# Masking the scores on GpSimd instead of VectorE, and a new order for the products of the next tile

## What was changed

The predicated copy of VectorE is replaced by two operations: ScalarE copies all scores from PSUM to `at`, and GpSimd zeroes the masked half of `at` in place. The scores of the next tile now wait for ScalarE's copy instead of the mask. In VectorE's body, `weigh` and `k_products` are moved from ahead of `xl` to behind it, `newton` from the end of the body to between `xl` and `weigh`, and the first of the two `norm` calls from the end to ahead of `xl`. The constant `seen` goes.

```diff
@@ gpsimd, body, after m2 @@
+                if has(m):
+                    apart(pool, (a_evac, m + 1))
+                    nc.gpsimd.affine_select(out=at[:].rearrange("p a n t -> p (a n) t"),
+                                            in_=at[:].rearrange("p a n t -> p (a n) t"),
+                                            compare_op=ALU.is_ge, fill=0.0, base=0,
+                                            pattern=[[0, H], [1, P]], channel_multiplier=-1).then_inc(at_done, 1)
@@ scalar, body, after inverse_squares @@
+                if has(m):
+                    act.wait_ge(a_mm, m + 1)
+                    wait(act, y_mm, m)
+                    nc.scalar.activation(at[:].rearrange("p a n t -> p (a n t)"),
+                                         bank[:, 2:4, :].rearrange("p b x -> p (b x)"), ACT.Copy).then_inc(a_evac, 1)
@@ vector, body @@
-                if has(m):
-                    dve.wait_ge(a_mm, m + 1)
-                    wait(dve, y_mm, m)
-                    dve.wait_ge(const_ready, 11)
-                    V.copy_predicated(at[:].rearrange("p a n t -> p (a n) t"), seen[:].bitcast(U32).unsqueeze(1).to_broadcast([P, H, P]),
-                                      bank[:, 2:4, :].rearrange("p b (n t) -> p (b n) t", t=P)).then_inc(at_done, 1)
...
-                if has(n):
-                    weigh(n)
-                    k_products(n)
                 fill(share - made[0])
+                if b == 0 and prep and c > 0:
+                    norm(2 * c + 2)
                 if has(m):
                     dve.wait_ge(xt_hi, m + 1)
                     wait(dve, h_mm, m)
                     V.tensor_tensor(xl[0:PR].rearrange("p c t -> p (c t)"), bank[0:PR, 7, :],
                                     xh[0:PR].rearrange("p c t -> p (c t)").bitcast(F32), ALU.subtract).then_inc(xt_lo, 1)
+                if b == 3 and prep:
+                    newton(2 * c + 2)
+                    newton(2 * c + 3)
                 if has(n):
+                    weigh(n)
+                    k_products(n)
                     q_products(n)
                 if n == 0:
                     weights_rest(0)
                     weights_rest(1)
-                if b == 3 and prep:
-                    newton(2 * c + 2)
-                    newton(2 * c + 3)
+                    norm(2)
                 if b == 0 and prep:
-                    norm(2 * c + 2)
                     norm(2 * c + 3)
@@ tensor, before the scores @@
-                    wait(pe, at_done, m)
+                    wait(pe, a_evac, m)
```

More of the change, by code:

```diff
@@ L151, in solu_moe_program @@
         causal = m1("causal", [P, P])
-        seen = m1("seen", [P, P])
         nmax = m1("nmax", [P, 2])
@@ L242, in solu_moe_program @@
         a_mm = sem("a_mm")
+        a_evac = sem("a_evac")
         at_done = sem("at_done")
@@ L519, in _ @@
                 nc.gpsimd.memset(md[:, NG], 1.0).then_inc(gaps_ready, 1)
[L520 to L523, removed]
+            pool.wait_ge(const_ready, 7)
             nc.gpsimd.affine_select(out=ident[:], in_=ident[:], compare_op=ALU.not_equal, fill=1.0,
@@ L568, in send_tags @@
                     pool.wait_ge(idle_sent, 16 * 6)
-                apart(pool, (pos_step, 5 * (k_ + 1)), (w_step, 3 * (k_ + 1)), (const_ready, 11))
+                apart(pool, (pos_step, 5 * (k_ + 1)), (w_step, 3 * (k_ + 1)), (const_ready, 9))
                 for e in range(2):
@@ L1300, in split_product @@
                     ins.then_inc(sem_, 1)
-            pe.wait_ge(const_ready, 11)
+            pe.wait_ge(const_ready, 9)
             def body(c, b, n):
```

## The program it belongs to

```python
for t in range(S):                      # S = 768; B = 4, H = 8, D = 48
    ...
    S_re, S_im = (new_re + kv, new_im)  # state: decayed, plus k v^T
    y[:, :, t] = np.einsum('bhd,bhde->bhe', q[:, :, t], S_re)
...
h = x @ w_in                            # x: 3072 x 384, w_in: 384 x 1024
sm = softmax(h); solu = h * sm
ln = (solu - mu) / np.sqrt(var + 1e-06) * g_ln
x = ln @ w_out
...
# top-2 of 8 experts per token, then
h = np.maximum(x[mask] @ w1[e], 0.0)
out[mask] += top2_w[mask, k, None] * (h @ w2[e])
```

## Baseline

| | before |
|---|---|
| median of 3 runs | 1376.61 us |
| the profiled execution's time | 1355.3 us |
| its span | 1353.6 us |
| granted TensorE clock, mean of the span | 0.934 |
| TensorE matmuls busy | 1127.7 us (83%) |
| VectorE busy | 901.2 us (67%) |
| ScalarE busy | 598.1 us (44%) |
| GpSimd busy | 433.8 us (32%) |

### One profiled run, no edit

The page is one execution under the profiler, slowest core; times in us unless marked ns, Lnnn a source line. Parts: engine busy times, 40 slices in busy tenths (PEclk is TensorE's granted clock), DMA queues, the critical chain, the costliest instruction groups (busy, mean ns, idle before and its releaser), DMA issues.

```text
span 1353.6 us, 21821 instructions
## 1 busy us (share of the span) xinstructions
PE 1127.7 (83%) x7864; PEld 979.5 (72%) x7864; DVE 901.2 (67%) x1739; ACT 598.1 (44%) x940; POOL 433.8 (32%) x394
## 2 busy tenths in 40 slices
PE   0016878978987997798999359999999999999996
PEld 0014656756765675576778359999999999999996
DVE  4849658845975885795564357667776667777762
ACT  4331543453364245343333145555555555555551
POOL 3020131133224123230322324444444444444431
PEclk9978988967998998898999669999999999999998
DMA  9320130030022111021120086677767676676650
GB/s 258 102 70 19 33 97 24 24 89 24 24 54 83 25 24 42 24 38 50 27 48 18 13 276 207 219 250 254 241 228 247 238 240 241 234 239 218 228 180 1
DMA packets 85979, 167.50 MB, mean 124 GB/s; under 512 B 18566, under 2 KB 57696, under 8 KB 85872
## 3 DMA queue, kind: packets, MB, share of 16 engines
q1 hardware_dynamic: 72432, 137.71, 32.5%
q0 software_dynamic: 13440, 28.40, 5.9%
HBM read 148.83 MB, written 21.92 MB: 126 GB/s over the span
## 4 chain that ended last, share of the span: by engine, by line
PE 49%; DVE 3%; issue 1%; ACT 1%; DMA 1%; POOL 1%; SPq 0%; POOLq 0%; DVEq 0%; ACTq 0%
PE bank L1298 20%; PE bank L1484 19%; PE bank L1360 3%; PE bank L1324 2%; PE bank L1289 2%; PE bank L1346 1%; PE bank L1399 1%; DVE qp L1017 1%; PE bank L1401 1%; DVE zl L1095 1%; DMA mine<-tags 0%; POOL tags L571 0%; PE bank L1381 0%; DMA xg<-xs,mine 0%; PE bank L1428 0%
## 5 line engine op out<-in xcount | busy, mean ns | idle before, releaser
L1298 PE MATMUL bank<-sxh,w1h 128*128 128x256 f32 x744 | 212.4, 285 | 1.9 <-DVE sxl L1244 1.9
L1298 PE MATMUL bank<-sxh,w1l 128*128 128x256 f32 x744 | 210.7, 283 | 0.0
L1298 PE MATMUL bank<-sxl,w1h 128*128 128x256 f32 x744 | 210.4, 283 | 0.0
L845 ACT ACTIVATE hh<-bank 128x256 fp32r<-128x256 f32 x248 | 95.3, 384 | 254.2 <-PE bank L1298 254.2
L1267 DVE SCALAR_TENSOR_TENSOR hl<-bank,hh 128x256 fp32r<-128x256 f32 x248 | 104.7, 422 | 117.7 <-ACT hh L845 117.7
L1484 PE MATMUL bank<-w2h,hh 128*128 128x384 f32 x496 | 167.7, 338 | 0.0
L1484 PE MATMUL bank<-w2l,hh 128*128 128x384 f32 x496 | 167.0, 337 | 0.0
L1484 PE MATMUL bank<-w2h,hl 128*128 128x384 f32 x496 | 166.8, 336 | 0.0
L642 POOL DMA_INDIRECT out<-yo,mine x62 | 78.0, 1258 | 276.8 <-DVE yo L1260 267.4
L1298 PEld LDWEIGHTS bank<-sxh,w1h 128*128 128x128 f32 x744 | 140.8, 189 | 2.3 <-DVE sxl L1244 2.3
L1298 PEld LDWEIGHTS bank<-sxh,w1l 128*128 128x128 f32 x744 | 141.9, 191 | 0.0
(11 more groups left out here) (184 smaller groups left out, 2559.9 us busy)
## 6 DMA issues: line engine op xcount, KB each, us to landing
raw<-in_w SPq DMA_DIRECT2D x62, 1536.0 KB, 7.0
ar<-in_a_re SPq DMA_DIRECT2D x6, 768.0 KB, 4.6
turn<-in_a_im SPq DMA_DIRECT2D x6, 768.0 KB, 6.3
qk<-in_q SPq DMA_DIRECT2D x48, 96.0 KB, 2.4
qk<-in_k SPq DMA_DIRECT2D x48, 96.0 KB, 2.6
out<-wide SPq DMA_DIRECT2D x9, 512.0 KB, 12.1
vt<-in_v SPq DMA_DIRECT2D x24, 192.0 KB, 2.7
xs<-x SPq DMA_DIRECT2D x24, 192.0 KB, 2.9
```

The costliest lines, as they stand in the source:

```text
L845: nc.scalar.activation(hh[:, f % NH, :], bank[:, f % 2, 0:CAP], ACT.Relu).then_inc(hh_done, 1)
L1298: ins = MM(dst, stationary[a_](cc), moving[b_](cc), start=(n_ == 0), stop=(n_ == len(terms) - 1))
```

## Expected

The attention tiles were taken as bound by a loop through TensorE, ScalarE and VectorE, not one engine. Order +40 to 50 us, mask -8, `norm` -8: about +25 to +30 us; forecast 1397 us, between 1367 and 1425 us.

## On the chip

The edit cost 1.1% of the run time.

The changed kernel took 1374.93 us (median of 20 runs, 1369.96 to 1379.22), the kernel before 1363.45 us (median of 20 runs, 1351.24 to 1383.84). The ratio is 1.0108, 95% interval 1.0089 to 1.0127: about 1.1% slower, within the 2% that count as the same. The ratios and intervals here leave out executions in a slower state, at a lower granted clock, and so differ a little from the quotients of the medians, which count every run. The profiled execution has a span of 1371.1 us against 1353.6 us. By the traces the whole difference between the two spans lies in the first phase: the last `xh` began at 732.61 us before and at 750.20 us after, 17.6 us later, and the spans differ by 17.5 us.

A forecast was written before the change was run, and what follows sets the result against it.

The forecast's parts named there:

- The idle place: VectorE ahead of `xl`: idle before 18 of 24, 52.4 us in all; work there was free, behind it is paid.
- The transposes: Start of TensorE's body: eight transposes of `kp` (0.92 us) now come after `kp`; with both calls 2.2 to 2.8 us per tile.
- what the mask's move gives back: VectorE's masked copy, 1.31 us per tile, counts only in 6 tiles that never wait for `xh`: 8 us.
- 8 us more to `norm`: One `norm` moved into VectorE's idle time ahead of `xl` gives perhaps 1.5 us in 5 tiles, 8 us.
- The order's term: `weigh` and `k_products` behind `xl` plus part of the transposes: 40 to 50 us over 18 tiles, before the gain from `norm`.
- The mask on two engines: ScalarE's copy (1 us) and GpSimd's mask (3.4 us) are just about covered by 4.35 us of result products; nothing added.
- its own sum: All terms of the first phase together: about +25 to +30 us; second phase unchanged.
- The strongest way to the other side: VectorE's freed 1.3 us counts in all 24 tiles, 31 us: loss cancelled or a gain, 1360 us; no separate chance given.

The follow-up runs named there:

- the first four experiments: Kernel before with only the mask moved 1363.37 us, or only the new order 1400.25; changed kernel, decay ahead of mask, 1414.57; kernel before, decay after scores, 1347.71.

## Looking back

### Why the prediction was right in direction and too large in size

**Main cause of the measured outcome.** `weigh` and `k_products` were moved from a place where VectorE stood idle to behind `xl`, and TensorE's body opens with the transposes of `kp`. TensorE now waits for `kp` in 19 bodies, 72.4 us in all, where it waited for `zl` for 66.0 us before and hardly for `kp` (0.25 us, once). With these two calls alone put back, the rest of the change left in place, the kernel took 1360.74 us (ratio 0.9948, 0.9902 to 0.9995) instead of 1374.93 us (ratio 1.0108). That is 14.2 us by the medians and 1.6% by the ratios, and the runs of the two kernels do not overlap (1344.73 to 1364.2 us, 1369.96 to 1379.22 us). With the mask moved and VectorE's whole old order the ratio was 1.0012; with the same but `weigh` and `k_products` behind `xl` it was 1.0216, so with `norm` and `newton` at their old places the two calls cost 2.0%.

**The idle place, right.** The prediction said that work ahead of `xl` was free in 18 of 24 tiles and is paid behind it. VectorE's wait ahead of `xl` grew from 52.4 to 69.0 us, and in the last tiles `xl` to `zl` holds the 2.05 us of the two calls more. But it was not paid alike in all tiles. From one `xh` to the next, the traces show 2.4 us more per step where the third tile of a chunk is prepared, 1.7 us more at the fourth and 1.1 us more in the last tiles, but 1.4 us less at the second.

**The transposes, right to count in part.** The prediction had the two calls and a part of the eight transposes of `kp` (0.92 us) delay the scores by 2.2 to 2.8 us. The row that it took the 0.92 us from shows eight transposes of `z`, in a tile without any of `kp`; those of `kp` took 1.04 us in the body below. In the bodies with transposes TensorE waits for `kp`, then does eight transposes and the first twelve hidden matmuls, and by then `zl` is there: one wait takes the place of the other. In the body of a chunk's second tile the time from `xh` to the scores went from 5.98 us (461.26 to 467.24 us before) to 7.20 us (463.65 to 470.85 us after), +1.2 us. So little, because the pair of `qp` operations gave 1.03 us of the 2.05 us back (2.32 us before, 1.29 us after): GpSimd's decay of the state ran beside it before and does not now. Without that the delay would have been 2.2 us, as an estimate from these numbers, at the lower end of the forecast. TensorE's timeline in that body before and after (the bracket is the wait ahead of it):

```profile
467.24 0.72 PE L1346 MATMUL bank<-qp,kp 64*128 64x128 f32 x8 [0.71 <-DVE zl L1095]
```

```profile
467.07 1.09 PE L1293 MATMUL bank<-ident,kp 128*128 128x128 f32 x8 [1.78 <-DVE kp L1035]
...
470.85 0.72 PE L1350 MATMUL bank<-qp,kp 64*128 64x128 f32 x8
```

**The step that failed: what the mask's move gives back.** The prediction put it at 8 us (1.3 us in 6 tiles where VectorE is behind), and gave 8 us more to `norm`. It gave `qp` no term and never asked what GpSimd does at that time. With the mask first in its order, GpSimd's decay of the state no longer runs beside VectorE's `qp` or `weigh`. With the new order alone, mask on VectorE, the kernel took 1400.25 us (ratio 1.0292); so under that order the mask's move is worth about 25 us (1400.25 - 1374.93), three times the 8 us. That the decay's place does it was shown from both sides: with the decay put back ahead of the mask the changed kernel took 1414.57 us, and the kernel before with nothing but the decay held until the scores are done took 1347.71 us (ratio 0.9871). These runs also split the 25 us: under the new order the decay's place is worth 39.6 us (1414.57 - 1374.93), and the rest of the mask's move, its way over ScalarE and GpSimd, costs 14.3 us (1414.57 - 1400.25), although it frees 1.3 us of VectorE per tile.

**The order's term, near, in part by luck.** The prediction had 40 to 50 us for the two calls less 8 us for `norm`, 32 to 42 us. The new order alone cost 36.5 us (1400.25 us against 1363.72 us beside it). But in that run the second half of `weigh` was stretched from 0.42 to 1.21 us by the decay, which the prediction did not have, and the early `newton` gained, which it did not have either.

**The early `newton`, missed.** The prediction gave no term to `newton`; at the old place its second pair of operations took 2.6 and 2.5 us beside GpSimd's `m2` (additions for the next chunk's decays), at the new one, ahead of `weigh`, 0.95 us. With `norm` and `newton` put back alone the kernel took 1395.81 us, 20.9 us above the change. How much of that is `norm` was not separated. The gain is one of the new order: with `weigh` and `k_products` ahead of `xl`, the early `norm` and `newton` brought the ratio only from 1.0012 to 0.9948, and the intervals overlap.

**The mask on two engines: covered, on a wrong size, but not free.** The prediction estimated 3.4 us for GpSimd's mask by the size of an addition; it took 1.17 us, behind a copy of 1.03 us, within the 4.35 us of result products. TensorE waited 2.4 us for it in the whole phase. The 14.3 us above are no wait for the mask; how they arise was not shown.

**The size.** The forecast of 1397 us was 2.5% above the 1363.45 us of before, the measured change is 1.1%. It started from three runs with a median of 1376.61 us, and 20 runs put that kernel at 1363.45 us. With its own sum of 25 to 30 us that median gives 1402 to 1407 us, so the forecast already stood below its sum. The strongest way to the other side (the freed 1.3 us counts in every tile) did not come: moving only the mask was worth nothing that could be measured (ratio 1.0012, 0.9967 to 1.0058).

### What to carry to other kernels

Before moving an operation of an engine that waits in each round, look at which side of the wait it stands: ahead of it work can be free, and behind it it can be paid in nearly every round, here 1.6 to 2.0% of the kernel's time for two calls of 2.05 us. Ask also what the other engines run at the new time. GpSimd work that nobody waits for soon can stretch VectorE's critical operations, and holding it back with a single wait made the kernel before 1.3% faster, where the whole change made it 1.1% slower.

### What the runs showed of the hardware that was not expected

**VectorE and GpSimd slow each other only for some operands.** `qp` (two inputs in SBUF) took 0.68 us alone and up to 1.50 us beside GpSimd's decay; half of `weigh` 0.42 and 1.24 us; a `newton` operation of 768 elements 0.95 and 2.6 us. `zl`, with one input from PSUM, took 1.21 to 1.23 us in all 24 tiles, before and after, also in four tiles after the change where it ran wholly beside GpSimd's additions of `m2`, as here (VectorE, then GpSimd):

```profile
412.75 1.23 DVE L1104 TENSOR_TENSOR zl<-bank,zh 128x1024 fp32r<-128x1024 f32 x1 [2.61 <-ACT zh L742]
410.41 3.62 POOL L530 TENSOR_TENSOR cum<-cum 128x768 f32<-128x768 f32 x2 [10.77 <-ACT cum L671]
```

GpSimd's addition in the decay took 1.35 us beside `qp` and 1.00 us alone. The Trainium skill, GPSIMD Engine Reference, section Specifications, names the SBUF interfaces as shared with VectorE, with contention for VectorE instructions in a 2-port perf mode or with two SBUF inputs. For two SBUF inputs these rows agree; no run here shows the perf mode apart.

**One step has two lengths, by the clock.** The spread of the kernel before (1351 to 1384 us) is wider than that of the changed one (1370 to 1379 us). Three steps of before that end in b = 0 (the first body of a chunk), with the same 161 matmuls and the same wait of 7.7 us on `zl`, as windows (length, TensorE busy, weight loads, VectorE, ScalarE, GpSimd, then the granted clock):

```profile
275.40:315.70 40.30, 32.57 (x161) 22.77 (x159) 18.01 (x30) 18.03 (x26) 12.43 (x11) 0.62 0.25 74
396.90:429.30 32.40, 24.68 (x161) 17.53 (x159) 18.00 (x30) 18.06 (x26) 11.59 (x11) 0.84 0.31 92
511.20:542.90 31.70, 23.98 (x161) 17.05 (x159) 18.01 (x30) 18.05 (x26) 11.61 (x11) 0.89 0.20 45
```

After the idle time the granted clock was 0.50, its lower level of 1.2 GHz. In the first step it stayed there from 285 to 312 us, while TensorE was busy for 24.5 of these 27 us; in the second it was 0.50 from 405 to 412 us, and then 2.4 GHz again. That makes a difference of 8 us. The Trainium skill, TensorE: Matmul & The Clock Gate, section "What's actually happening", says that "the default state is throttled, and activity releases the throttle"; the fall after idle time agrees with it. Why the release came so late in the first step, no run here shows. The trace of the change has no such step, that with `weigh` and `k_products` put back has two of 39.9 us, that with `norm` and `newton` put back one of 42.4 us, and that of before with the decay held back one of 38.1 us. The clock also goes with the spread of whole runs: of 13 runs of the kernel before, taken beside the first four experiments, the shortest (1351.72 us) had a mean granted clock of 0.938 and the longest (1386.15 us) one of 0.905. That such steps make this spread is likely but not shown, and whether the change makes them rarer was not settled, since each kernel was traced once.
